# Weight sums moved to the first four experts, and the first output tiles prepared earlier, in a fused fp32 attention, MoE and MLP kernel

## The edit

The sums are made behind experts 0, 1, 2 and 3. The addresses of `gt1` move into the third chunk of `stage`, and tile 1 is loaded after the fifth step of the last group. The slope of tile 0 is split over two steps, one step and two steps earlier, and ScalarE rounds tile 0 a step earlier. The two adds of P4 and P5 with the same `part[2]` become one that reads two PSUM banks.

```diff
@@ memory
         neg_first = sb("neg_first", [P, KFF, P], c=under)
+        sb("gt1_pad", [P, CW], c=under)
+        gt_1 = sb("gt1", [P, KFF, P], c=under)
         under.close()
         stage = sb("stage", [P, CH, CW])
...
-        gt_1 = sb("gt1", [P, KFF, P], c=under)
+        sb("g_hi1_pad", [P, CW], c=under)
...
-        ps_p = [pb(f"ps_p{i}", [P, DM], c=pd) for i in range(7)]
-        ps_o = [pb("ps_o0", [P, DM], c=pd), ps_p[P1]]
+        ps_pp = pb("ps_p", [P, 7, DM], c=pd)
+        ps_p = [ps_pp[:, i, 0:TH] for i in range(7)]
+        ps_o = [pb("ps_o0", [P, DM], c=pd)[:], ps_pp[:, P1, :]]
@@ SyncE
-            with sp.Fori(1, E // 2) as pair:
-                load_raw(pair - 1)
-                for par in range(2):
-                    e = 2 * pair + par
-                    for i in range(CH):
-                        load_weights(e * CH + i, i, expert_chunk(e, i), (e - 1) * CH + i + 1)
-                    if par == 0:
-                        store_sums(pair - 1)
-            load_raw(3)
+            def load_expert(e):
+                for i in range(CH):
+                    load_weights(e * CH + i, i, expert_chunk(e, i), (e - 1) * CH + i + 1)
+
+            load_raw(0)
+            with sp.Fori(0, 3) as k:
+                load_expert(k + 2)
+                store_sums(k)
+                load_raw(k + 1)
+            load_expert(5)
+            store_sums(3)
+            with sp.Fori(6, E) as e:
+                load_expert(e)
...
             for i in range(7):
-                if i == 2:
-                    store_sums(3)
                 load_weights(E * CH + i, i % CH, block_of[i], (E - 1) * CH + i + 1)
...
             for c in range(NP):
                 store_acts(B - 1, c)
+                if c == 4:
+                    sp.wait_ge(wo_lo_ready, 8)
+                    load_acts(1, 0, 1, False)
...
-            sp.wait_ge(product_ready[P3], B * NP)
-            load_acts(1, 0, 1, False)
@@ ScalarE
-                        if c == 6:
+                        if c == 5:
                             tile_high(0, 0)
@@ VectorE
-                    if par == 0:
+                    if sums:
...
+            with dve.Fori(0, 2) as pair:
+                experts(pair, True)
+            with dve.Fori(2, E // 2) as pair:
+                experts(pair, False)
...
-                    add(gb[par][:, 1, 0:TH], P4, n, part[2][:], c21_ready)
                     if ahead:
                         low(g + 1, P6)
-                    add(gb[par][:, 1, TH:TB], P5, n, part[2][:], c22_ready)
+                    dve.wait_ge(product_ready[P5], n + 1)
+                    dve.tensor_tensor(gb[par][:, 1, :].rearrange("p (a t) -> p a t", a=2), ps_pp[:, P4:P5 + 1, 0:TH],
+                                      part[2][:].unsqueeze(1).to_broadcast([P, 2, TH]), ALU.add).then_inc(c22_ready, 1)
...
-                        if c == 5:
-                            rectify(0, 0, 1)
+                        if c == 3:
+                            dve.wait_ge(wo_lo_ready, 8)
+                            negative(0, 0, 1, neg_first)
+                        if c == 4:
+                            rectify(0, 0, neg_first)
                         if c == 6:
                             tile_low(0, 0)
```

More of the change, by code:

```diff
@@ L320, in build @@
         p1_copied, u2_ready, u3_ready, u5_ready = sem("p1_copied"), sem("u2_ready"), sem("u3_ready"), sem("u5_ready")
-        c11_ready, c21_ready, c22_ready, c12_ready = sem("c11_ready"), sem("c21_ready"), sem("c22_ready"), sem("c12_ready")
+        c11_ready, c22_ready, c12_ready = sem("c11_ready"), sem("c22_ready"), sem("c12_ready")
         acts_stored = [[sem(f"acts_stored{h}{i}") for i in range(2)] for h in range(2)]
@@ L883, in copy_p1 @@
                     act.wait_ge(u2_ready, n)
-                act.activation(part[0][:], ps_p[P1][:, 0:TH], ACT.Copy).then_inc(p1_copied, 1)
+                act.activation(part[0][:], ps_p[P1], ACT.Copy).then_inc(p1_copied, 1)
             def group(g, last=False):
@@ L920, in tile @@
                 act.wait_ge(o_stored[k % 2], 16 * (2 * g + k // 2 + 1))
-                act.activation(orow[:, k % 2, :], ps_o[k % 2][:], ACT.Copy, scale=gate[:, bass.ds(t, 1)])\
+                act.activation(orow[:, k % 2, :], ps_o[k % 2], ACT.Copy, scale=gate[:, bass.ds(t, 1)])\
                    .then_inc(o_copied, 1)
@@ L1158, in _, with experts @@
             dve.reciprocal(gate[:], gsume[:]).then_inc(gate_ready, 1)
-            with dve.Fori(0, E // 2) as pair:
+            def experts(pair, sums):
                 for par in range(2):
@@ L1171, in _ @@
                             rest_chunk(CH * (e + 1) + 2 * i + c, 2 * i + c, 2 * i + c, 1 - par)
-                    if par == 0:
-                        dve.wait_ge(raw_loaded, 64 * pair + 64)
+                    if sums:
+                        dve.wait_ge(raw_loaded, 64 * e + 64)
                         dve.tensor_tensor(sum_w[:, 0], raw_w[:, 2], raw_w[:, 3], ALU.add).then_inc(s1_made, 1)
                         dve.tensor_tensor(sum_w[:, 2], raw_w[:, 0], raw_w[:, 2], ALU.subtract)
-                        dve.wait_ge(s1_made, pair + 1)
+                        dve.wait_ge(s1_made, e + 1)
                         dve.tensor_tensor(sum_w[:, 1], sum_w[:, 0], raw_w[:, 0], ALU.subtract).then_inc(s2_made, 1)
-                        dve.wait_ge(s2_made, pair + 1)
+                        dve.wait_ge(s2_made, e + 1)
                         dve.tensor_tensor(sum_w[:, 3], raw_w[:, 1], sum_w[:, 1], ALU.subtract).then_inc(sums_made, 1)
+            with dve.Fori(0, 2) as pair:
+                experts(pair, True)
+            with dve.Fori(2, E // 2) as pair:
+                experts(pair, False)
             for i in range(3):
@@ L1214, in add @@
                 dve.wait_ge(product_ready[product], n + 1)
-                dve.tensor_tensor(out, ps_p[product][:, 0:TH], other, ALU.add).then_inc(done, 1)
+                dve.tensor_tensor(out, ps_p[product], other, ALU.add).then_inc(done, 1)
             def group(g, last=False):
@@ L1263, in group, with negative, rectify @@
                             dve.tensor_tensor(w_out(w_lo, f), raw_out(f), w_out(w_hi, f).bitcast(F32), ALU.subtract)                               .then_inc(wo_lo_ready, 1)
-                        if c == 5:
-                            rectify(0, 0, 1)
+                        if c == 3:
[3 more added lines that the diff above has]
+                            rectify(0, 0, neg_first)
                         if c == 6:
                             tile_low(0, 0)
-            def rectify(t, k, use):
-                out = neg_first[:] if isinstance(t, int) and t == 0 else neg_[:]
+            def negative(t, k, use, neg=neg_):
                 dve.wait_ge(g_loaded[k % 2], 16 * use)
-                dve.scalar_tensor_tensor(out=out, in0=gt[k % 2][:], scalar=0.0,
-                                         in1=alpha[:].unsqueeze(2).to_broadcast([P, KFF, P]), op0=ALU.min, op1=ALU.mult)                   .then_inc(neg_ready, 1)
+                dve.scalar_tensor_tensor(out=neg[:], in0=gt[k % 2][:], scalar=0.0,
+                                         in1=alpha[:].unsqueeze(2).to_broadcast([P, KFF, P]), op0=ALU.min, op1=ALU.mult)\
+                   .then_inc(neg_ready, 1)
+            def rectify(t, k, neg=neg_):
                 dve.wait_ge(neg_ready, t + 1)
-                dve.scalar_tensor_tensor(out=gt[k % 2][:], in0=gt[k % 2][:], scalar=0.0, in1=out, op0=ALU.max, op1=ALU.add)                   .then_inc(g_ready, 1)
+                dve.scalar_tensor_tensor(out=gt[k % 2][:], in0=gt[k % 2][:], scalar=0.0, in1=neg[:], op0=ALU.max, op1=ALU.add)\
+                   .then_inc(g_ready, 1)
             def tile_low(t, k):
@@ L1294, in _, with tile @@
             group(B - 1, last=True)
-            rectify(1, 1, 1)
-            tile_low(1, 1)
+            def tile(t, k, use):
+                negative(t, k, use)
+                rectify(t, k)
+                tile_low(t, k)
+            tile(1, 1, 1)
             with dve.Fori(0, B - 1) as g:
                 for k in range(4):
-                    rectify(4 * g + k + 2, k % 2, 2 * g + 2 + k // 2)
-                    tile_low(4 * g + k + 2, k)
+                    tile(4 * g + k + 2, k, 2 * g + 2 + k // 2)
             for k in range(4):
-                rectify(XT - 2 + k, k % 2, 2 * B if k < 2 else 2 * B + 4)
-                tile_low(XT - 2 + k, k)
+                tile(XT - 2 + k, k, 2 * B if k < 2 else 2 * B + 4)
         @block.tensor
@@ L1515, in _ @@
                     pe.matmul(ps_h[0][:, 0:P], ident[:], ident[:], start=True, stop=True).then_inc(expert_done, 1)
-            free = {P1: p1_copied, P2: c11_ready, P6: u2_ready, P7: u3_ready, P4: c21_ready, P5: u5_ready, P3: c12_ready}
+            free = {P1: p1_copied, P2: c11_ready, P6: u2_ready, P7: u3_ready, P4: c22_ready, P5: u5_ready, P3: c12_ready}
             def product(p, g, c):
@@ L1529, in product @@
                 for k in range(2):
```

(6 more changed lines are left out.)

## The computation

```python
def reference(x, state, expert_emb, tau, w1, w2, w_in, w_out, alpha):
    x = attention_read(x, state)  # 4096 token rows and 256 state rows of 512
    # MoE, top 1 of 8 experts
    logits = norm(x) @ norm(expert_emb).T / tau
    e = argmax(logits, 1); gate = softmax(logits)[e]
    out[mask] = gate[mask, None] * (np.maximum(x[mask] @ w1[e], 0) @ w2[e])
    # second pass: MLP, d_model 512, d_ff 2048
    h = out @ w_in
    g = np.maximum(h, 0.0) + alpha * np.minimum(h, 0.0)
    return g @ w_out
```

## Where the time went without the edit

| | |
|---|---|
| time, median of 3 | 1428.1 us |
| profiled execution: time, span | 1427.68 us, 1425.9 us |
| TensorE matmul busy | 1332.2 us (93%) |
| VectorE, ScalarE busy | 836.2 us (59%), 424.4 us (30%) |
| share of TensorE in the chain that ended last | 88% |
| adds of products on VectorE (L1215) | 256 of 436 ns |
| slope and rest of a tile on VectorE (L1273, L1280) | 2292 ns each |
| rounding of a tile on ScalarE (L904) | 1.9 us |
| `gt<-acts`, `stage<-in_moe_w`, to landing | 6.1 us, 5.2 us |
| last expert's last matmul, first matmul of the second pass | 658.4 us, 684.1 us |
| tile 0 on TensorE; tile 1 starts | 1029.2 to 1040.7 us; 1049.4 us |

### Profiler output for the unedited kernel

One profiled execution on the slowest core, in us unless ns is written; L12 is line 12 of the kernel. 1 busy time (PEld: TensorE's weight loads), 2 busy tenths in 40 slices (PEclk: granted clock), 3 DMA queues, 4 the chain that ended last, 5 costly groups with the idle time before them and its releaser, 6 DMA issues.

```text
span 1425.9 us, 22268 instructions
## 1 busy us (share of the span) xinstructions
PE 1332.2 (93%) x7701; PEld 1147.1 (80%) x7702; DVE 836.2 (59%) x1134; ACT 424.4 (30%) x623; POOL 187.2 (13%) x234
## 2 busy tenths in 40 slices
PE   4999589999979999994899999999979999999998
PEld 3877468888868888883799999999958888888886
DVE  3777653223555535255688777778855665656653
ACT  5887241111333313234221211122312222222221
POOL 4564112111212212121000000000000000000000
PEclk9999699999999999997899999999989999999999
DMA  7785263112537325227733343444244434444453
GB/s 266 271 274 186 67 214 103 42 39 74 192 117 234 117 98 189 76 96 225 224 124 129 117 148 130 136 141 139 94 127 116 110 110 118 125 125 111 110 116 54
DMA packets 180847, 195.47 MB, mean 137 GB/s; under 512 B 25296, under 2 KB 130768, under 8 KB 180176
## 3 DMA queue, kind: packets, MB, share of 16 engines
q1 hardware_dynamic: 173552, 174.61, 39.1%
q0 software_dynamic: 6112, 19.93, 4.1%
q10 hardware_dynamic: 1152, 0.56, 0.2%
HBM read 127.16 MB, written 67.37 MB: 136 GB/s over the span
## 4 chain that ended last, share of the span: by engine, by line
PE 88%; DVE 3%; DMA 3%; ACT 2%; issue 2%; DVEq 0%; ACTq 0%; POOL 0%; SPq 0%; POOLq 0%
PE ps_p L359 12%; PE ps_p L361 12%; PE ps_p L360 12%; PE ps_h L359 5%; PE ps_h L361 5%; PE ps_h L360 5%; PE ps_y L359 5%; PE ps_y L361 5%; PE ps_y L360 5%; PE ps_o L359 4%; PE ps_o L361 4%; PE ps_o L360 4%; PE ps_hT L1473 2%; DMA stage<-sums_w 2%; PE ps_sr L1364 1%
## 5 line engine op out<-in xcount | busy, mean ns | idle before, releaser
L359 PE MATMUL ps_p<-b_hi,w_hi 128*128 128x272 f32 x896 | 258.2, 288 | 0.7 <-DVE gb L1215 0.7
L361 PE MATMUL ps_p<-b_hi,w_lo 128*128 128x272 f32 x896 | 258.6, 289 | 0.0
L360 PE MATMUL ps_p<-b_lo,w_hi 128*128 128x272 f32 x896 | 258.6, 289 | 0.0
L359 PEld LDWEIGHTS ps_p<-b_hi,w_hi 128*128 128x128 f32 x896 | 168.9, 188 | 1.0 <-DVE gb L1215 0.9
L361 PEld LDWEIGHTS ps_p<-b_hi,w_lo 128*128 128x128 f32 x896 | 168.9, 189 | 0.0
L360 PEld LDWEIGHTS ps_p<-b_lo,w_hi 128*128 128x128 f32 x896 | 168.3, 188 | 0.1
L1215 DVE TENSOR_TENSOR gb<-ps_p,part 128x272 f32<-128x272 f32 x256 | 105.6, 436 | 48.0 <-PE ps_p L361 47.3
L359 PE MATMUL ps_h<-w_hi,xgT_hi 128*128 128x512 f32 x296 | 121.7, 411 | 9.6 <-DVE w_lo L940 7.7
L1135 DVE COPY hid<-ps_h 128x512 f32<-128x512 f32 x74 | 51.2, 692 | 134.7 <-PE ps_h L361 128.0
L359 PE MATMUL ps_y<-w_hi,hidT_hi 128*128 128x512 f32 x296 | 122.7, 415 | 0.0
L1273 DVE SCALAR_TENSOR_TENSOR neg<-gt,alpha 128x2048 f32<-128x2048 f32 x33 | 75.6, 2292 | 79.6 <-DMA gt<-acts 79.6
(11 more groups left out here) (214 smaller groups left out, 2402.0 us busy)
## 6 DMA issues: line engine op xcount, KB each, us to landing
acts<-gb SPq DMA_DIRECT2D x128, 272.0 KB, 2.1
stage<-in_moe_w SPq DMA_DIRECT2D x32, 1024.0 KB, 5.2
gt<-acts SPq DMA_DIRECT2D x32, 1024.0 KB, 6.1
xs_all<-in_xT SPq DMA_DIRECT2D x8, 1024.0 KB, 6.3
xN_all<-in_xN SPq DMA_DIRECT2D x8, 1024.0 KB, 6.1
rows_x<-xrow SPq DMA_DIRECT2D x32, 256.0 KB, 2.5
out_rows<-orow SPq DMA_DIRECT2D x32, 256.0 KB, 2.0
yz<-rows_y SPq DMA_DIRECT2D x30, 256.0 KB, 3.1
```

Of the source, the lines that this page charges most:

```text
L359: pe.matmul(out, s_hi, m_hi, start=start, stop=False)
L360: pe.matmul(out, s_hi, m_lo, start=False, stop=False)
L361: return pe.matmul(out, s_lo, m_hi, start=False, stop=stop)
```

## Expected

TensorE was taken to bound the kernel, so only its idle stretches could be bought back: 2.45 us before the second pass plus 12.8 us between products and output tiles, 15.2 us, giving 1413.0 us, between 1409.5 and 1417.0.

## Measured

Faster: a run takes 1.1% less time than it did.

The kernel after takes 1412.71 us (median of 4 runs, 1412.56 to 1413.91) against 1427.55 us before (4 runs): 14.8 us less, a ratio of 0.9892 with a 95% interval of 0.988 to 0.9904. The profiled execution has a span of 1411.1 us instead of 1425.9 us.

The account below looks back on a forecast made before the run.

Parts of the forecast that it names:

- The early load of tile 1: Before tile 1 of the second pass: its VectorE work fits almost exactly under tile 0, saving 8.7 us of idle.
- The clock: Behind the idle time before tile 1: twelve matmuls at 0.43 us instead of 0.24 us, 2.3 us to come back.
- The slope of tile 0: Before tile 0: split in two parts of 2.3 us, it no longer holds up an add; saves 1.1 and 0.7 us.
- The sums: Between last expert and second pass: block 4 loads once block 0's first subtraction ends, 2.45 us earlier; splits stay in series.
- The common add of two banks: In the products: adding two banks at once shortens VectorE work that TensorE did not wait for, gaining nothing.
- The slower side: Experts 2 to 4 each wait 7.7 us for late loads: 23 us lost, 1436 us; slower by over 0.2%: 0.02.

## Afterwards

### Why the prediction was right

The forecast was 1413.0 us, and 1412.71 us was measured. The mechanisms held; that the number came out within 0.3 us is partly luck, since misses of single terms cancelled. The main cause of the gain is that tile 1 of the second pass no longer comes late: with its early load into the stage area alone, the kernel took 1418.1 us instead of 1427.5 us.

- **The early load of tile 1** was to give back all of the 8.7 us that TensorE stood still before it. It gave 7.4: 1.3 us stayed idle. VectorE binds there. Its work for tile 1 (slope, then the rest behind ScalarE's rounding) takes 8.9 us and starts only after the last subtractions for `w_out`, 3.7 us after the start of tile 0, while tile 0 takes 11.4 us (1024.3 to 1035.7 us). The prediction set 8.9 us of work against the 11.5 us of tile 0, called the margin under 1 us and warned that tile 1 may come late, but its sum counted all 8.7 us. It named no start for that work, and the start 3.7 us into tile 0 turned the margin into 1.3 us too little. In a later kernel, with 1.3 us idle there, moving two of those subtractions to GpSimd took them away (1407.6 to 1406.0 us).
- **The clock** was to give 2.3 us, read from twelve matmuls at 0.43 us behind the idle time. From the start of tile 1 to the end the kernel after needs 2.4 us less. Filling the idle time with 36 useless matmuls, and changing nothing else, gave 2.0 us (1425.6 against 1427.6 us) and raised the granted clock from 0.83 to 1.00 in that stretch. It was the idle time that slowed tile 1. The size of the term is partly luck: in three other kernels the same 8.6 to 8.8 us of idle time cost 2.2, 1.6 and 1.4 us.
- **The slope of tile 0** was to give 1.8 us, the sum of two waits. The stretch from the first product to tile 0 is 2.4 us shorter, of which about 2.1 us are the slope and 0.3 us a first product whose clock had risen already. The split slope alone, without the early load, took 1424.3 us instead of 1427.5 us; the 1.1 us over those 2.1 us lie in stretches that the slope doesn't touch, the matmuls behind two idle times among them, which ran at a higher clock.
- **The sums** were to give 2.45 us and not the 14 us of transfers that left the chain, since blocks 4 to 6 are loaded where block 0 still lies. TensorE's wait before the second pass fell from 25.6 to 22.9 us, and with the sums moved alone the kernel took 1425.2 us instead of 1427.5 us. The bound itself was shown by loading blocks 4 and 5 elsewhere: the wait fell again, from 22.9 to 16.3 us, and the time from 1412.7 to 1408.2 us.
- **The common add of two banks** was to give nothing. Alone it took 9.2 us off VectorE and the kernel needed 1428.3 against 1427.5 us. Without it the kernel after took 1.4 us more, with overlapping intervals; none of its waits on TensorE was longer, and 1.25 us of the difference lay before the end of the last expert, where the code is the same. 1.0 us of that arose near 420 us, where the granted clock was 0.87 and not 0.91. The last expert ends at 657.9 to 659.9 us in the thirteen traces; the clock at that place accounts for about 1 us of it, why it differs stays open, and this bounds how finely any of these terms can be read.
- **The slower side** supposed that earlier sums make the weights of experts 2 to 4 late, for 23 us. No such wait appears: the one of 7.7 us at expert 1 is still the only one of its kind.

The sums are close: predicted 2.45 + 1.8 + 8.7 + 2.3 = 15.2 us (for sums, slope, early load and clock), found 2.7 + 2.4 + 7.5 + 2.4 = 15.0 us between the last expert and the end, and 14.8 us in the measured times. The early load fell short by 1.2 us, and the slope and the sums made up 0.8 us of it. The four parts alone give 2.3 + 9.4 + 3.2 - 0.8 = 14.1 us.

### What to carry to other kernels

When a piece leaves a serial chain, ask for the next resource that holds the same instruction before counting the piece's length. Here about 14 us of DMA left, and 2.7 us of waiting went, because the next load needed a chunk of the stage area. On TensorE, which binds here, an idle stretch of 8.7 us cost its length and up to 2.4 us of slow matmuls after it, and filling it with useless ones gave back the second part. Price a shorter instruction on another engine at nothing unless a wait names it. Before a difference of 1 us between two kernels is explained, cut both traces at the same matmuls and compare the granted clock in the stretch where it arises.

### What the runs showed that I had not expected

- VectorE and GpSimd exclude each other in such subtractions. A VectorE subtraction of 128 x 2048 fp32 elements with both inputs in SBUF, 2.29 us by itself, took 6.13 us when GpSimd was already in a subtraction of its own of 5.73 us. It ended 2.15 us after GpSimd's, so it had waited and not shared. The Trainium skill says so in "SBUF — State Buffer", section "SBUF: two separate sides": the port pair is an exclusive lock, held for the whole instruction, and a VectorE instruction with two SBUF inputs takes it against a GpSimd instruction that reads SBUF. This trace agrees with 6.13 us, and so does the undisturbed other case: VectorE adds with one input in PSUM ran at 0.43 us while GpSimd subtracted.
- It works the other way round too, and the trace of the kernel before already had it. Of its eight GpSimd subtractions of 128 x 528, five took 1.32 to 1.34 us. The three that started while VectorE was in a 2.29 us subtraction took 2.7 to 2.8 us; one that waited and one that did not:

```profile
79.87 2.29 DVE L940 TENSOR_TENSOR w_lo<-stage,w_hi  x1
80.61 2.72 POOL L619 TENSOR_TENSOR stB_lo<-stB,stB_hi 128x528 fp32r<-128x528 f32 x1 [2.65 <-ACT stB_hi L738]
...
96.33 1.32 POOL L619 TENSOR_TENSOR stB_lo<-stB,stB_hi 128x528 fp32r<-128x528 f32 x1 [2.65 <-ACT stB_hi L738]
```

- GpSimd's 5.73 us for 128 x 2048 therefore hold a wait as well: in that trace it started at 667.34 us, and VectorE's subtraction of block 4 ran to 668.72 us. From GpSimd's 1.33 us for 128 x 528 and 2.91 us for 128 x 1280, the subtraction by itself would take about 4.5 us (an estimate), twice VectorE's 2.29 us.
- One add over two PSUM banks (128 x 544) took 0.72 us, where two adds of 128 x 272 back to back took 0.79 us.
- A shorter wait ahead of the second pass did not always shorten the time. In the later kernel with block 5 back on VectorE, with 1.2 us less wait than with block 5 on GpSimd, the first product ran at 0.43 us instead of 0.29 us, and the span was the same 1404.7 us. That the shorter wait caused the slow matmuls is not shown: behind almost equal waits of 22.8 and 22.9 us, one trace has them and the other has not.
